# A chunked recurrent attention with two MLPs on one core: loads, filler products and small steps of the opening in another order

## The chip, the cores and the metric

The kernel runs on one core of a Trainium2 chip. The metric is the device time of one execution in microseconds (us). Engines run side by side and meet at semaphores: TensorE multiplies, VectorE and ScalarE do elementwise work, GpSimd a triangular solve per cycle, SyncE issues most DMAs.

## The reference

Three stages follow each other. The first is a recurrence over 768 steps with a 48x48 state for each of 32 (batch, head) pairs; the others are MLPs on 3072 tokens.

```python
k_n = k / (norm(k) + 1e-06)
for t in range(S):
    y[:, :, t] = q_t @ state
    v_old = state^T k_t
    state += beta_t * outer(k_t, v_t - v_old)
x = y as [3072, 384]
x = maximum(x @ w_in, 0) ** 2 @ w_out          # w_in 384x2048
h = maximum(maximum(x @ w1, x @ w2), x @ w3)    # 384x768 each
out = h @ w_out2
```

## The kernel before

The recurrence is cut into 12 chunks of 64 steps; two chunks form a cycle, six cycles in all. In a chunk the Gram products k·k (`kk`, line 551) are scaled by the row norms and beta, a triangular system is solved in 31 steps (`substitute`, lines 112 and 118), and products with its inverse and with the state give the chunk's outputs (`x_block`, `g_block`, `f_d`, `su`, `first_y`/`second_y`/`y`, `k_s`, `qk`; lines 551 to 695). The first solve (chunks 0 and 1) runs on VectorE, later ones on GpSimd.

The opening does cycle 0 alone, since nothing else can start before its outputs are the MLP's input. After it the loop runs `UPS + LAG` units; unit n is one of 16 hidden blocks of 128 of cycle i. In a unit TensorE does `up(n)` (nine products of 512 columns into one bank), then `down(n-2)` (nine more); between them the next cycle's attention pieces stand at half-unit numbers h (0 to 31), by the table `FIRST_PLAN` for cycle 0 and `LATER_PLAN` for the others. ScalarE does relu, VectorE the square `sq`, ScalarE its rounded half `sq_hi`, VectorE the rest `sq_lo`. All products of the MLPs are three products of split operands (`three_products`, lines 75, 76, 79). The weights of the first MLP come in eight pieces (`load_piece`), each split by `split_high` on ScalarE and `split_low` on VectorE (line 888), in the opening and in cycle 0's units.

Each engine works through its own list in written order, so a wait holds all that is behind it. SyncE's list (lines 404 to 440) is the order of the loads: k of chunks 0 and 1, the rows of k for the second cycle's norms, k of chunks 2 and 3, q, v, the rows again in another layout, the weights. Two groups of products in TensorE's opening have no reader: three on `kz` behind step 8 of the solve (line 738, six records) and eight on `win` before the loop (line 755). Their results are overwritten.

The norms of cycle i take squares, sums, a root and eight small VectorE instructions (`norms`, line 870). In the opening, `square_sums` (line 1140) does 32 small ScalarE instructions with an accumulator for the second and again for the third cycle's rows.

Of the kernel before, what the change touches and what calls it, by code (L numbers as in the profile page):

```python
# [40 lines left out]
FC = 4  # L41
# [7 lines left out]
Plan = namedtuple("Plan", "inverse turned x_even kk_even gx_even kk_odd blocks ks_even fd_even y_even ks_odd fd_odd y_odd squares sums root norms")  # L49
FIRST_PLAN = Plan(13, 14, 15, 5, 17, 8, 16, 17, 19, 21, 23, 25, 27, 27, 28, 30, 31)  # L50
LATER_PLAN = Plan(2, 4, 4, 5, 7, 8, 9, 10, 12, 15, 18, 20, 23, 24, 25, 27, 30)
LATE_NORMS = 2
NORMS_AT = 26
# [72 lines left out]
def build(nc, qT, kT, kn, vn, beta, w_in, w_out, w1, w2, w3, w_out2, out):  # L126
# [85 lines left out]
    def his_before(i):  # L212
        return sum(len(pieces[j][1]) for j in range(i))
# [5 lines left out]
    with ExitStack() as ctx:  # L219
        bank = ctx.enter_context(nc.psum_tensor("psum", [P, 8, TT], F32))  # L220
        s = named({name: ctx.enter_context(nc.semaphore(name)) for name in (
            "units_ready kz_zero kd_zero kt_zero kg_zero qa_zero fz_zero nz_zero sw_zero mask_ready "
            "qa1_zero kt23_zero rows_squared beta_in rows_in0 rows_late0 rows_in1 rows_in2 rows_in ssq_ready root_ready norm_link c_ready cs_in "
            "kz_in kd_in kt1_in kt2_in kt3_in kg_in q_in q1_in kn_in v_in "
# [105 lines left out]
        def _(sp):  # L330
# [76 lines left out]
            load_k_first(1)  # L407
            sp.dma_start(rows_of[1][:], kn[1]).then_inc(s.rows_in1, 16)
            load_k_first(2)
# [121 lines left out]
        def _(pe):  # L531
# [83 lines left out]
            def g_block(c, b):  # L615
                pe.wait_ge(s.xt_ready, 2 * (c + 1))
                pe.wait_ge(s.fz_ready, c // 2 + 1)
                if c > 1:
                    pe.wait_ge(s.s_ready, 2 * c)
                for p in range(PAIRS):  # L620
                    for h in range(2):
                        last = g_product(c, b, p, h)
                last.then_inc(s.g_done, 1)
# [46 lines left out]
            def second_y():  # L670
                pe.wait_ge(s.y_ready, 2)
                pe.wait_ge(s.w_ready, 4)
                for at in (3, 2, 0, 1):
                    for u in range(at, PAIRS, BP):
                        for h in range(2):
                            last = y_product(1, u, h, slice(0, P))
                    if at == 2:
                        last.then_inc(s.y67_done, 1)
                last.then_inc(s.y_done, 1)
# [54 lines left out]
            first_qk(0, 0)  # L734
            pe.wait_ge(s.cg_ready, 2)
            pe.wait_ge(s.dve_link, 2 + 4 * 24)
            for _ in range(3):
                nc.tensor.matmul(bank[:, 2, :], d.kz[:, 0:2, :].rearrange("p u t -> p (u t)"), d.kz[:, 0:8, :].rearrange("p u t -> p (u t)"), start=True, stop=True)
            x_block(0, 2)
            x_block(1, 3)  # L740
            g_block(0, 2)
            f_d(0)
            g_block(1, 3)
            pe.wait_ge(s.sw_zero, 1)
            su(0)
            first_y()
            first_qk(1, 2)
            k_s(1)
            f_d(1)
            second_y()  # L750
            su(1)
            pe.wait_ge(s.wt_hi, his_before(1))
            w = main["win0"][0]
            for _ in range(8):
                nc.tensor.matmul(bank[:, 1, :], w[:, 0, 0:P], w[:, 0, :], start=True, stop=True)

# [90 lines left out]
        def _(dve):  # L847
# [17 lines left out]
            def sums(i):  # L865
                dve.wait_ge(s.rows_squared, i - 2)
                nc.vector.reduce_sum(d.ssq[:, tile_cols(i)], rows_of[i][:], AX_X).then_inc(s.ssq_ready, 1)
# [96 lines left out]
            def attention(i, h):  # L964
                a, g = i + 1, i + 2
                if a > LAST:
                    return
                ca, cb, at = 2 * a, 2 * a + 1, plan_of(i)
                if i == 0 and h == LATE_NORMS:
                    norms(2)  # L970
# [76 lines left out]
            take_blocks(1)  # L1047
            first_take_qk(0, 0, (0,))
            take_fd(0)
            first_take_qk(0, 0, (1,))  # L1050
# [4 lines left out]
            first_take_qk(1, 2, (1,))  # L1055
            take_fd(1)
            dve.wait_ge(s.y_done, 2)
            dve.wait_ge(s.y_ready, 3)
# [7 lines left out]
            split_x(0)  # L1066
            split_low(1, 0, FC)
            take_su(1)

# [44 lines left out]
        def _(act):  # L1114
# [20 lines left out]

            def square_sums(i):
                act.wait_ge(rows_in[i], 16)
                for u in range(UNITS):
                    at = i * UNITS + u
                    ins = nc.scalar.activation(rows_of[i][:, u, :], rows_of[i][:, u, :], ACT.Square, accum_out=d.ssq[:, at:at + 1])  # L1140
                ins.then_inc(s.ssq_ready, 1)

            def square_rows(i):
                act.wait_ge(s.rows_in, 16 * (i - 2))
                nc.scalar.activation(rows_of[i][:], rows_of[i][:], ACT.Square).then_inc(s.rows_squared, 1)
# [88 lines left out]
            root(0)  # L1234
            square_sums(1)
            root(1)
# [3 lines left out]
            split_high(0)  # L1240
            square_sums(2)
            root(2)
            take_x(0, 2)
# [3 lines left out]
            keep_left(1)  # L1247
            take_g(1, 3)
            first_take_y()
            split_high(1)  # L1250
            load_kg(4)
# [100 lines left out]
```

## Time and profile before

| what | us |
|---|---|
| median of three runs | 891.19 (890.81 to 891.24) |
| the profiled execution | 890.73 |
| its span, first to last instruction | 888.9 |
| TensorE busy in the span | 838.3 (94%) |
| VectorE busy | 453.9 (51%) |
| ScalarE busy | 310.6 (35%) |
| GpSimd busy | 245.9 (28%) |

The profiled execution's 890.73 is the span and 1.83 around it. Lines of the timeline give start, duration, engine, line, what was written from what, a count and in brackets the idle time before and what ended it. A product of 512 columns is shown longer than the distance to the next one, since products overlap; distances count. A product with f32 operands has two records. The granted clock is given as a share of 2.4 GHz: 1.00 or, at 1.2 GHz, 0.50.

### The profile page before, as it was taken

How to read it: one execution, taken by the hardware profiler on the slowest of the kernel's cores; microseconds unless marked ns; L12 is line 12 of the kernel's file. 1: busy time of each engine (PE TensorE's matmuls, PEld its weight loads, DVE VectorE, ACT ScalarE, POOL GpSimd, SP SyncE). 2: the span in 40 equal slices, each digit the busy share in tenths (PEclk: the TensorE clock that was granted, in tenths of full speed). 3: DMA queues.
4: the chain of work that ended last, by engine and by line, in shares of the span. 5: the costliest groups of instructions: out<-in, count | busy, mean ns of one | idle time of the engine just before them, and what ended most of it. 6: DMA issues, size and time to landing. Idle time of an engine off the chain costs nothing.

```text
span 888.9 us, 22550 instructions
## 1 busy us (share of the span) xinstructions
PE 838.3 (94%) x9930; PEld 704.7 (79%) x9930; DVE 453.9 (51%) x676; ACT 310.6 (35%) x668; POOL 245.9 (28%) x362
## 2 busy tenths in 40 slices
PE   2577999899999999999999999999999999999998
PEld 2366878778877887788878888878989888898988
DVE  6976688766556655665455444343232232313231
ACT  7753453352235223522352335331222221212211
POOL 4088059418801880188000006220000000000000
PEclk8577999999999999999999999999999999999999
DMA  9818224314221422131212071120200101020001
GB/s 223 194 40 179 64 67 133 64 56 116 70 59 56 115 70 61 56 90 42 60 47 82 17 190 36 54 71 1 71 1 27 44 10 63 1 72 1 35 1 36
DMA packets 43938, 59.46 MB, mean 67 GB/s; under 512 B 8448, under 2 KB 28160, under 8 KB 43840
## 3 DMA queue, kind: packets, MB, share of 16 engines
q1 hardware_dynamic: 41664, 53.99, 22.7%
q10 hardware_dynamic: 2176, 4.03, 1.6%
q8 instruction: 78, 1.28, 0.6%
q14 instruction: 20, 0.16, 0.1%
HBM read 47.28 MB, written 9.44 MB: 64 GB/s over the span
## 4 chain that ended last, share of the span: by engine, by line
PE 85%; DVE 8%; issue 3%; ACT 2%; DMA 1%; ACTq 0%; POOL 0%; SPq 0%; DVEq 0%; POOLq 0%
PE psum L75 25%; PE psum L79 24%; PE psum L76 24%; PE psum L654 2%; PE psum L551 2%; PE psum L695 2%; PE psum L648 1%; PE psum L592 1%; DVE sq L1076 1%; DVE wout L888 1%; PE psum L602 1%; DVE sol_f L118 1%; PE psum L597 1%; PE psum L577 1%; DVE x_lo L1064 1%
## 5 line engine op out<-in xcount | busy, mean ns | idle before, releaser
L1076 DVE TENSOR_TENSOR sq<-relu 128x512 f32<-128x512 f32 x96 | 75.3, 785 | 121.9 <-ACT relu L1277 121.5
L79 PE MATMUL psum<-x_lo,wb 128*128 128x512 f32 x324 | 126.1, 389 | 0.0
L76 PE MATMUL psum<-x_hi,wb 128*128 128x512 f32 x324 | 126.1, 389 | 0.0
L75 PE MATMUL psum<-x_hi,wb 128*128 128x512 f32 x324 | 126.0, 389 | 0.0
L1277 ACT ACTIVATE relu<-psum 128x512 f32<-128x512 f32 x96 | 57.4, 598 | 184.1 <-PE psum L79 184.0
L75 PE MATMUL psum<-x_hi,win 128*128 128x512 f32 x288 | 116.0, 403 | 4.8 <-ACT relu L1277 4.7
L75 PE MATMUL psum<-sq_hi,wout 128*128 128x512 f32 x288 | 115.3, 400 | 1.4 <-DVE sq_lo L1081 1.0
L79 PE MATMUL psum<-x_lo,win 128*128 128x512 f32 x288 | 113.4, 394 | 3.3 <-DVE x_lo L1064 3.3
L76 PE MATMUL psum<-x_hi,win 128*128 128x512 f32 x288 | 113.0, 392 | 0.0
L79 PE MATMUL psum<-sq_lo,wout 128*128 128x512 f32 x288 | 112.6, 391 | 0.0
L76 PE MATMUL psum<-sq_hi,wout 128*128 128x512 f32 x288 | 112.6, 391 | 0.0
L118 POOL TENSOR_TENSOR sol_f<-sol_f,sol_tmp 128x31 f32<-128x31 f32 (+15 forms) x155 | 105.1, 678 | 12.1
L112 POOL TENSOR_TENSOR sol_tmp<-sol_b,sol_f 128x31 f32<-128x31 f32 (+15 forms) x155 | 86.3, 557 | 51.4 <-DVE sol_b L903 39.5
L1081 DVE TENSOR_TENSOR sq_lo<-sq,sq_hi 128x512 fp32r<-128x512 f32 x96 | 72.1, 751 | 52.8 <-ACT sq_hi L1284 52.8
L1284 ACT ACTIVATE sq_hi<-sq 128x512 fp32r<-128x512 f32 x96 | 60.6, 631 | 90.1 <-DVE sq L1076 85.7
L1101 DVE TENSOR_TENSOR ab_t<-a_t,psum 128x512 f32<-128x512 f32 x36 | 24.8, 688 | 129.3 <-PE psum L79 129.3
L1308 ACT ACTIVATE h_hi<-h_t 128x512 fp32r<-128x512 f32 x36 | 22.8, 632 | 151.7 <-DVE h_t L1104 151.7
L79 PEld LDWEIGHTS psum<-x_lo,wb 128*128 128x128 f32 x324 | 60.8, 188 | 12.6
L76 PEld LDWEIGHTS psum<-x_hi,wb 128*128 128x128 f32 x324 | 60.8, 188 | 12.5
L75 PEld LDWEIGHTS psum<-x_hi,wb 128*128 128x128 f32 x324 | 60.8, 188 | 12.5
L75 PEld LDWEIGHTS psum<-x_hi,win 128*128 128x128 f32 x288 | 54.4, 189 | 17.8 <-ACT relu L1277 5.9
L79 PEld LDWEIGHTS psum<-x_lo,win 128*128 128x128 f32 x288 | 54.5, 189 | 16.3 <-DVE x_lo L1064 4.5
(134 smaller groups left out, 1291.9 us busy)
## 6 DMA issues: line engine op xcount, KB each, us to landing
qa<-in_qT SPq DMA_DIRECT2D x24, 192.0 KB, 3.9
v_t<-in_vn SPq DMA_DIRECT2D x12, 384.0 KB, 3.5
nz<-in_kn SPq DMA_DIRECT2D x24, 192.0 KB, 4.6
x2T<-x SPq DMA_DIRECT2D x6, 768.0 KB, 4.2
x_raw<-x2T SPq DMA_DIRECT2D x6, 768.0 KB, 4.4
out_dram<-o_t SPq DMA_DIRECT2D x24, 192.0 KB, 1.9
kz<-in_kT SPq DMA_DIRECT2D x22, 192.0 KB, 3.7
raw_wb<-in_w SPq DMA_DIRECT2D x18, 192.0 KB, 4.2
```

Source lines behind the costliest of these rows:

```text
L75: nc.tensor.matmul(out, lhs_hi, rhs_hi, start=first, stop=False)
L76: nc.tensor.matmul(out, lhs_lo, rhs_hi, start=False, stop=False)
L79: return nc.tensor.matmul(out, lhs_hi, rhs_lo, start=False, stop=last)
L112: taken.append(linked(ops.tensor_tensor(tmp, b[:, 0:r, r:r + 1].broadcast_to(shape), f[:, r:r + 1, c0:c1].broadcast_to(shape), ALU.mult)))
L118: new = ops.tensor_tensor(f[:, 0:r, c0:c1], f[:, 0:r, c0:c1], tmp, ALU.subtract)
L551: last = nc.tensor.matmul(out_at, mine, k if b == 0 else mine.unsqueeze(1).broadcast_to([64, 2, HALF]), start=True, stop=True)
L1076: nc.vector.tensor_tensor(d.sq[:], d.relu[:], d.relu[:], ALU.mult).then_inc(s.sq_ready, 1)
L1081: nc.vector.tensor_tensor(d.sq_lo[n % NH][:], d.sq[:], d.sq_hi[n % NH][:].bitcast(F32), ALU.subtract).then_inc(s.sqlo_ready, 1)
L1101: nc.vector.tensor_tensor(m2.ab_t[f % 2][:], m2.a_t[f % 2][:], pb(f)[:, 1, :], ALU.max).then_inc(s.ab_ready, 1)
L1277: nc.scalar.activation(d.relu[:], ph, ACT.Relu).then_inc(s.relu_ready, 1)
L1284: nc.scalar.activation(d.sq_hi[n % NH][:], d.sq[:], ACT.Copy).then_inc(s.sqhi_ready, 1)
L1308: nc.scalar.activation(m2.h_hi[:, f, :], m2.h_t[f % 2][:], ACT.Copy).then_inc(s.hhi_ready, 1)
```

## The change

SyncE's list: the second cycle's rows of k are loaded in two halves, the second behind the first chunk's Gram products, and everything behind them waits for the second chunk's (`kk_done` 2). TensorE's list: products without a reader (`warm`) stand in eight pairs between steps of the first solve, and in groups of three to six between the later blocks of the opening; the old groups go. ScalarE: the third cycle's squares are one instruction (`square_rows(2)`) in place of 32, its `root` and `split_high(1)` stand elsewhere. VectorE: it sums these squares in a gap of the opening (`sums(2)`), does `split_low(1)` before the last copy of the opening, and moves `take_su(1)` (the state after chunk 1) to half-unit 1 and the third cycle's norms from half-unit 2 to 4. The tables move the last output product of cycle 0 from half-unit 27 to 28 with its sums from 28 to 29, and in later cycles squares, sums, root and norms from 24, 25, 27, 30 to 22, 24, 26, 28.

```diff
-FIRST_PLAN = Plan(13, 14, 15, 5, 17, 8, 16, 17, 19, 21, 23, 25, 27, 27, 28, 30, 31)
-LATER_PLAN = Plan(2, 4, 4, 5, 7, 8, 9, 10, 12, 15, 18, 20, 23, 24, 25, 27, 30)
-LATE_NORMS = 2
+FIRST_PLAN = Plan(13, 14, 15, 5, 17, 8, 16, 17, 19, 21, 23, 25, 28, 27, 29, 30, 31)
+LATER_PLAN = Plan(2, 4, 4, 5, 7, 8, 9, 10, 12, 15, 18, 20, 23, 22, 24, 26, 28)
+STATE_AT, LATE_NORMS = 1, 4
...
             load_k(0)
             load_k_first(1)
-            sp.dma_start(rows_of[1][:], kn[1]).then_inc(s.rows_in1, 16)
+            sp.dma_start(rows_of[1][:, units(0), :], kn[1, :, units(0), :]).then_inc(s.rows_in1, 16)
+            sp.wait_ge(s.kk_done, 1)
+            sp.dma_start(rows_of[1][:, units(1), :], kn[1, :, units(1), :]).then_inc(s.rows_late1, 16)
+            sp.wait_ge(s.kk_done, 2)
             load_k_first(2)
...
             first_qk(0, 0)
-            pe.wait_ge(s.cg_ready, 2)
-            pe.wait_ge(s.dve_link, 2 + 4 * 24)
-            for _ in range(3):
-                nc.tensor.matmul(bank[:, 2, :], d.kz[:, 0:2, :].rearrange("p u t -> p (u t)"), d.kz[:, 0:8, :].rearrange("p u t -> p (u t)"), start=True, stop=True)
+            pe.wait_ge(s.cg_ready, 4)
+            pe.wait_ge(s.wt_hi, his_before(1))
+
+            def warm(n, b):
+                w = main["win0"][0]
+                for _ in range(n):
+                    nc.tensor.matmul(bank[:, b, :], w[:, 0, 0:P], w[:, 0, :], start=True, stop=True)
+
+            for r in range(10, 2, -1):
+                pe.wait_ge(s.dve_link, 4 + 4 * (HALF - 1 - r))
+                warm(2, 7)
+            pe.wait_ge(s.solved, 2)
+            warm(5, 7)
             x_block(0, 2)
             x_block(1, 3)
             g_block(0, 2)
+            warm(4, 7)
             f_d(0)
             g_block(1, 3)
+            warm(3, 7)
...
             k_s(1)
+            warm(4, 5)
             f_d(1)
+            warm(6, 0)
             second_y()
             su(1)
-            pe.wait_ge(s.wt_hi, his_before(1))
-            w = main["win0"][0]
-            for _ in range(8):
-                nc.tensor.matmul(bank[:, 1, :], w[:, 0, 0:P], w[:, 0, :], start=True, stop=True)
+            warm(4, 1)
...
+                if i == 0 and h == STATE_AT:
+                    take_su(1)
                 if i == 0 and h == LATE_NORMS:
                     norms(2)
...
             first_take_qk(0, 0, (0,))
+            sums(2)
             take_fd(0)
...
             take_fd(1)
+            split_low(1, 0, FC)
             dve.wait_ge(s.y_done, 2)
...
             split_x(0)
-            split_low(1, 0, FC)
-            take_su(1)
...
-            square_sums(1)
+            second_square_sums()
             root(1)
...
             split_high(0)
-            square_sums(2)
-            root(2)
+            square_rows(2)
             take_x(0, 2)
...
             take_g(1, 3)
+            root(2)
+            split_high(1)
             first_take_y()
-            split_high(1)
```

SyncE's first loads, with the semaphores they wait for: before,

```order
L404 DMA beta_all<-in_beta 128x6x32
L335 DMA kz<-in_kT 48x2x512 [waits kz_zero]
L335 DMA kz<-in_kT 48x2x512
L348 DMA kz_first<-in_kT 48x2x512 [waits kt_zero]
L348 DMA kz_first<-in_kT 48x2x512
L408 DMA rows_first<-in_kn 128x1536
L348 DMA kz_first<-in_kT 48x2x512 [waits kt23_zero]
```

and now (`kk_done` counts finished Gram products of a chunk):

```order
L335 DMA kz<-in_kT 48x2x512 [waits kz_zero]
L335 DMA kz<-in_kT 48x2x512
L348 DMA kz_first<-in_kT 48x2x512 [waits kt_zero]
L348 DMA kz_first<-in_kT 48x2x512
L408 DMA rows_first<-in_kn 128x768
L410 DMA rows_first<-in_kn 128x768 [waits kk_done]
L348 DMA kz_first<-in_kT 48x2x512 [waits kt23_zero,kk_done]
```

The rows of k went from one load to two, and both the second half and all later loads stand behind a wait.

TensorE from the last Gram products to the loop (`win` is the first weight piece, read by the products without a reader): before,

```order
L564 MATMUL psum<-qa,kz 64x64 x32
L738 MATMUL psum<-kz 128x512 x3
L597 MATMUL psum<-f,cg 32x32 x64
L602 MATMUL psum<-fz,f 32x32 x32
L648 MATMUL psum<-d_t,fz 64x48 x32
L602 MATMUL psum<-fz,f 32x32 x32
L695 MATMUL psum<-sw,nz 48x48 x32
```

and now:

```order
L567 MATMUL psum<-qa,kz 64x64 x32
L744 MATMUL psum<-win 128x512 x21
L600 MATMUL psum<-f,cg 32x32 x64
L605 MATMUL psum<-fz,f 32x32 x32
L744 MATMUL psum<-win 128x512 x4
L651 MATMUL psum<-d_t,fz 64x48 x32
L605 MATMUL psum<-fz,f 32x32 x32
L744 MATMUL psum<-win 128x512 x3
L698 MATMUL psum<-sw,nz 48x48 x32
```

Where three products stood ahead of `x_block`, 21 stand, and four and three more stand between the blocks behind it.

VectorE from the end of the opening into the loop (lines 888/901 are weight splits, 962/975 the state, 873 to 880 and 886 to 893 the norms): before,

```order
L1059 COPY x_raw<-psum 48x12x64
L1064 TENSOR_TENSOR x_lo<-x_raw,x_hi 128x512 x3
L888 TENSOR_TENSOR wout<-raw_wout,wout 128x384 x4
L962 TENSOR_TENSOR sw<-sw,psum 48x768 x2
L1076 TENSOR_TENSOR sq<-relu 128x512
L1081 TENSOR_TENSOR sq_lo<-sq,sq_hi 128x512
L1076 TENSOR_TENSOR sq<-relu 128x512
L873 TENSOR_SCALAR norm_all<-norm_all 128x32
```

and now:

```order
L901 TENSOR_TENSOR wout<-raw_wout,wout 128x384 x4
L1076 COPY x_raw<-psum 48x12x64
L1081 TENSOR_TENSOR x_lo<-x_raw,x_hi 128x512 x3
L1091 TENSOR_TENSOR sq<-relu 128x512
L1096 TENSOR_TENSOR sq_lo<-sq,sq_hi 128x512
L975 TENSOR_TENSOR sw<-sw,psum 48x768 x2
L1091 TENSOR_TENSOR sq<-relu 128x512
L1096 TENSOR_TENSOR sq_lo<-sq,sq_hi 128x512
L1091 TENSOR_TENSOR sq<-relu 128x512
L886 TENSOR_SCALAR norm_all<-norm_all 128x32
```

The split went ahead of the copy, the state behind the first `sq_lo`, and the norms from the second `sq` to the third.

## Rows read from the trace of the kernel before

**Rows 1.** Windows view: stretch, length, busy us by engine, clock, DMA share, GB/s.

```profile
90.00:171.00 81.00, 76.60 (x1394) 63.45 (x1393) 63.11 (x72) 36.24 (x66) 43.12 (x66) 1.00 0.29 80
```

**Rows 2.** Timeline of TensorE: start, us, line, operation, count, idle time before.

```profile
8.10 2.05 PE L551 MATMUL psum<-kz 64*32 64x64 f32 x128 [8.10 <-DMA kz<-in_kT]
...
9.90 1.44 PE L551 MATMUL psum<-kz_first 64*32 64x64 f32 x95
...
17.05 2.04 PE L551 MATMUL psum<-kz_first 64*32 64x64 f32 x128 [5.71 <-issue]
...
26.81 2.04 PE L551 MATMUL psum<-kz_first 64*32 64x64 f32 x128 [7.72 <-issue]
...
44.62 2.32 PE L597 MATMUL psum<-f,cg 32*32 32x32 f32 x128
...
48.07 1.18 PE L602 MATMUL psum<-fz,f 32*32 32x32 f32 x41 [0.29 <-issue]
```

**Rows 3.** DMA queues on the page: packets, MB, share of 16 engines.

```profile
q8 instruction: 78, 1.28, 0.6%
```

**Rows 4.** Timeline of VectorE around the first solve.

```profile
17.84 1.23 DVE L897 TENSOR_TENSOR cg<-psum,c_all 128x1024 f32<-128x1024 f32 x1 [4.98 <-PE psum L551]
...
21.05 0.19 DVE L112 TENSOR_TENSOR relu<-sol_b,sol_f 128x31 f32<-128x31 f32 x1
...
42.44 1.97 DVE L909 STREAM_TRANSPOSE f<-sol_f 128x1024 f32<-128x1024 f32 x1
```

**Rows 5.** Timeline of ScalarE, 19 to 40 us.

```profile
20.02 3.71 ACT L1152 ACTIVATE d_t<-v_t,norm_all 128x48 f32<-128x48 f32 x16
...
29.61 3.39 ACT L1133 ACTIVATE cg<-psum,c_all 128x64 f32<-128x64 f32 x16 [5.87 <-DVE c_all L1041]
...
36.69 1.78 ACT L1126 ACTIVATE win<-raw_win 128x512 fp32r<-128x512 f32 x3
```

**Rows 6.** Windows view, one stretch under the weight loads.

```profile
34.00:44.00 10.00, 7.80 (x64) 4.69 (x60) 9.97 (x55) 10.00 (x69) 1.45 (x2) 0.50 0.99 235
```

**Rows 7.** Windows view: after the wait at 80 us; the eight norms.

```profile
83.90:89.00 5.10, 5.05 (x12) 3.98 (x13) 4.39 (x12) 2.79 (x6) 4.47 (x9) 0.50 1.08 265
...
85.01:87.77 2.76, 2.76 (x8) 2.17 (x7) 2.50 (x9) 2.19 (x4) 2.37 (x6) 0.50 1.05 260
```

**Rows 8.** Timeline of TensorE: state updates and outputs, opening and loop.

```profile
54.75 2.80 PE L695 MATMUL psum<-sw,nz 128*48 128x48 f32 x64 [0.41 <-DVE sw L953]
...
66.60 3.68 PE L654 MATMUL psum<-qa,sw 128*64 128x64 f32 x64 [2.15 <-DVE sw L953]
...
135.38 2.08 PE L654 MATMUL psum<-qa,sw 128*64 128x64 f32 x64 [0.45 <-DVE qa L929]
...
137.27 1.64 PE L695 MATMUL psum<-sw,nz 128*48 128x48 f32 x64
```

**Rows 9.** Chain that ended last, 76 to 83 us: start, us, what.

```profile
76.39 3.50 DVE wout L888 x4
...
81.89 0.87 DVE sq L1076
```

**Rows 10.** Timeline of VectorE, the last copy of the opening.

```profile
70.32 0.96 DVE L1059 COPY x_raw<-psum 48x768 f32<-48x768 f32 x1 [3.87 <-PE psum L654]
```

**Rows 11.** Timeline of ScalarE, the first relu of the loop.

```profile
76.98 0.60 ACT L1277 ACTIVATE relu<-psum 128x512 f32<-128x512 f32 x1 [2.65 <-PE psum L79]
```

**Rows 12.** Timeline of TensorE, the first product of the sixth hidden block.

```profile
102.26 0.39 PE L75 MATMUL psum<-x_hi,win 128*128 128x512 f32 x1
```

**Rows 13.** Timeline of VectorE: one split without, one beside a GpSimd solve.

```profile
93.41 1.89 DVE L888 TENSOR_TENSOR win<-raw_win,win 128x512 fp32r<-128x512 f32 x3
...
135.16 2.85 DVE L888 TENSOR_TENSOR win<-raw_win,win 128x512 fp32r<-128x512 f32 x3
```

**Rows 14.** Timeline of TensorE, the output product of chunk 3.

```profile
158.44 2.09 PE L654 MATMUL psum<-qa,sw 128*64 128x64 f32 x64 [2.34 <-DVE qa L929]
```

**Rows 15.** Timeline of TensorE, first block after the second loop cycle.

```profile
260.34 0.50 PE L79 MATMUL psum<-x_lo,win 128*128 128x512 f32 x1 [1.64 <-DVE x_lo L1064]
```

More of the change, by code:

```diff
@@ L222, in build @@
             "units_ready kz_zero kd_zero kt_zero kg_zero qa_zero fz_zero nz_zero sw_zero mask_ready "
-            "qa1_zero kt23_zero rows_squared beta_in rows_in0 rows_late0 rows_in1 rows_in2 rows_in ssq_ready root_ready norm_link c_ready cs_in "
+            "qa1_zero kt23_zero rows_squared beta_in rows_in0 rows_late0 rows_in1 rows_late1 rows_in2 rows_in ssq_ready root_ready norm_link c_ready cs_in "
             "kz_in kd_in kt1_in kt2_in kt3_in kg_in q_in q1_in kn_in v_in "
@@ L865, in sums @@
             def sums(i):
-                dve.wait_ge(s.rows_squared, i - 2)
+                dve.wait_ge(s.rows_squared, i - 1)
                 nc.vector.reduce_sum(d.ssq[:, tile_cols(i)], rows_of[i][:], AX_X).then_inc(s.ssq_ready, 1)
@@ L1134, in take_kk, with second_square_sums @@
                 ins.then_inc(s.cg_ready, 1)
[L1136 to L1140, printed above, removed]
+            def second_square_sums():
+                for c, landed in enumerate((s.rows_in1, s.rows_late1)):
+                    act.wait_ge(landed, 16)
+                    for u in range(PAIRS):
+                        at = UNITS + c * PAIRS + u
+                        ins = nc.scalar.activation(rows_of[1][:, c * PAIRS + u, :], rows_of[1][:, c * PAIRS + u, :], ACT.Square,
+                                                   accum_out=d.ssq[:, at:at + 1])
                 ins.then_inc(s.ssq_ready, 1)
             def square_rows(i):
-                act.wait_ge(s.rows_in, 16 * (i - 2))
+                if i == 2:
+                    act.wait_ge(s.rows_in2, 16)
+                else:
+                    act.wait_ge(s.rows_in, 16 * (i - 2))
                 nc.scalar.activation(rows_of[i][:], rows_of[i][:], ACT.Square).then_inc(s.rows_squared, 1)
```

## The prediction

> **What bounds the kernel now.** I read the windows first: from 90 us on TensorE is busy 76.6 of 81 us at the full clock, granted 1.00, 2.4 GHz [rows 1], and the page's slices stay full to the end. There only what stops TensorE counts. The opening, up to the loop's first relu, is a chain through all engines; I read it by the chain of waits and each engine's timeline.
>
> It first breaks in the Gram products. TensorE does 128 + 95 records from 8.10 and stops with all operands landed; it goes on at 17.05, does 128 records, stops to 26.81, and so on, with idle time "issue" that no semaphore ended [rows 2]. The stops come every 128 records (128 weight loads, 128 products), and the queue named instruction moved 78 packets of 1.28 MB, 16 KB each, and 78 x 256 is TensorE's count of some 20,000 instructions [rows 3]. So I read a stop as a block of 256 instructions not yet fetched. The block that went on at 17.05 was asked for, as I read it, when the block before it was entered, 95 records into the first chunk, at 9.4: 7.65 us behind full data queues. The stop at 48.07, with the queues empty, began its wait the same way 24 records into `x_block` [rows 2], at 45.0: 3.05 us. VectorE waited 4.98 us for the first stop before its second scaling at 17.84; the solve runs from 21.05 and its result is turned at 42.44 [rows 4].
>
> **The change, part by part** (before, then now, in us of the span).
>
> *Hold.* Ahead of the hold stand the loads that landed by 9.9 and half the rows. With 3.05 as the quiet price the block would be there at 12.45; half the rows still move until about 11, so I take 13.0, nearer the quiet row than the full one. The last 33 records take 0.77: second chunk done 17.82, now 13.8. Ends: 13.2, and no gain at all. The solve's 21.4 us do not change, so its end moves from 42.41 to 38.4 and the inverse from 44.4 to 40.4. Its norms need the second rows' root 2.5 us in, now 19.5; the 32 squares of 0.225 can run in halves from about 11 and 14 and end at 18.2, so the later half costs nothing; without that cover, its delay one for one.
>
> *What is queued behind the hold.* SyncE issues from 13.9, one per 0.47. v is the seventh load; 4 x 192, 2 x 192 and 384 KB at 235 GB/s [rows 6] from 15.9 land it at 22.6, against 20.0. ScalarE then needs 3.7 for v, twice 3.39 for the scalings (their constants come at 25.5 now, 29.6 before) and 1.78 for the first weight piece [rows 5]: 34.9 instead of 38.5. This frees the 21 products ahead of `x_block`. At the half clock one takes 0.43, at the full 0.23; the clock was low there before. The products that began on a low clock at 83.9 ran at 0.50 for 5.1 us before it rose [rows 7]. With 5.0 here, 11.7 at 0.43 and 9.3 at 0.23 end at 42.0. So `x_block` starts at 41.9 (44.62 before), 1.5 later than its operand; ends 40.4 and 43.9 (all at the half clock). The removed groups cost nothing before: the three ended when the inverse was ready, the eight ran during the last DMA.
>
> *The next stop.* The loads kept the queues full (share 0.99 [rows 6]) until 44 and rested 30 to 34; that rest goes to the front, so they still end at 44 to 45. The block that `g_block` needs is asked for at 41.9: 45.0 if quiet, 46.4 with half the rest of the loads ahead, which I take (48.07 before); end 49.4. So `g_block` ends at 47.4, not 49.25: the hold's 4.0 are down to 1.9.
>
> *Opening behind it.* The filler products are there for the clock. At the half clock `su` took 2.80 and `second_y` 3.68, at the full 1.64 and 2.08 [rows 8]. At the full clock, which I expect with TensorE busy most of the time, `f_d(0)` gives 1.0, `su(0)` 1.1 and the blocks up to `k_s` 0.7; half of `second_y`, on which the last DMA waits, gives 1.0. The rest to the loop, VectorE 1.2 to 1.9 per step, stays. 1.9 + 1.0 + 1.1 + 0.7 + 1.0 is 5.7, and 0.2 for `x_lo`: relu 0 ends 5.9 earlier. The groups of 4, 3, 4 and 6 fit waits of 1.2 to 2.1 at 0.23 each (0.7 to 1.4). `sums(2)`, 1.75, fits VectorE's wait of 3.2 for `f_d(0)`; the one square instruction replaces 7.3 of ScalarE that nothing waited for. `split_low(1)` took 3.5 in the chain with two state adds behind it, and `sq` began only at 81.89 [rows 9]; now it fits the 3.87 that VectorE waited ahead of the last copy [rows 10], and if not, its excess up to 1 us hides under the DMA.
>
> *Loop, units 0 to 4.* Relu 0 ended at 77.58 [rows 11] and unit 5 began at 102.26 [rows 12]: 24.7. Before, TensorE waited 4.0 for the split and the state, and the products after it ran 12 in 5.1 us at 0.50 instead of 0.23 each [rows 7], 2.4 lost. Now, from relu 0: `sq`, `sq_hi`, `sq_lo` to 2.4, the state to 4.35, `sq` 1 to 5.2, ScalarE's piece 2 to 7.55, relu 2 to 8.2, `sq` 2 to 9.05, then the norms, 2.76 [rows 7], to 11.8, `sq_lo` 2 to 12.6, a scaling 1.23 to 13.85, and `split_low(2)`. That split takes 1.89 alone and 2.85 beside a solve [rows 13]; the solve on GpSimd ends 14.7 in, so 2.5: 16.4. Unit 4 needs this piece, and TensorE, without it, would come there at 12.6: a new wait of 3.8. Unit 4, one Gram block 1.45 and `down(2)` then put unit 5 at 21.95, 2.7 better. But a wait of 4.0 lowered the clock before, so I take the same 2.4 off: 0.3 better. Ends 0 and 5.
>
> The Trainium skill, page "SBUF — State Buffer", section "Who interferes with whom", says that a VectorE instruction with two SBUF inputs contends with a GpSimd instruction that reads SBUF. The two splits agree, and it speaks against this change, which brings more of the loop beside the solve; by the price alone, 1.89, the forecast would be 0.6 lower, and by the price beside a solve throughout 0.4 higher.
>
> *Moved steps.* The output product of chunk 3 waited 2.34 for VectorE [rows 14]; with `up(14)` ahead of it 0.45 is left, but its outputs reach the next cycle's input 2 later and stop unit 16 by some 0.85: 1.2 better (0 to 2). After cycles 1 and 2 the first block waited for `x_lo`, 1.64 by the row and 1.8 by the products' distance [rows 15], because the norms ran first; at half-unit 28 they meet a unit with room. Twice 1.8: 3.6 (0 to 3.7).
>
> **Sum.** 5.9 + 0.3 + 1.2 + 3.6 = 11.0. The profiled execution's 890.73 becomes 879.7; it lies 0.46 under the median, so I forecast 880.2.
>
> **Rivals.**
> *The clock holds and the fetches are quiet.* A wait of 2.3 ahead of chunk 3's output [rows 14] left the clock at 1.00, so 3.8 may too. Then 2.4 in the loop and 1.5 at `g_block` come on top: 876.3. Against it: the 4.0 that lowered it. 28%.
>
> *The fillers do not hold the clock.* Between waits TensorE was busy before too, and the clock fell twice in the opening. At the half clock the 3.8 above go, and the groups overrun their waits by some 0.5: 884.5. 14%.
>
> *The hold frees nothing.* If the stop at 11.3 has another cause than the full queues, the second chunk still ends at 17.8 and every held load is 4 later: fillers to 46, the queues full to 49, `g_block` at 51.3 instead of 47.4: 884.1. For it: I see the fetch only through counts. Against it: the stop at 48.07 was 0.29, those under full queues 5.7 and 7.7 [rows 2]. 8%.
>
> The Trainium skill, page "Runtime: NRT & Kernel Launch", section "Instruction fetch mechanics", says that instructions come in blocks of 256 by a DMA queue of the engine and that crossing a block is mostly hidden. By that rule this rival is the case, 884.1; the trace agrees on the 256 and not on hidden.
>
> *Slower: the fetch becomes the bound.* From `x_block` to `second_y` TensorE passes five or six more blocks, with 42 fillers in place of 11 among them. From 17.05 to 26.81 one took 9.8 [rows 2] where the quiet price is 3.05. Two more such stops cost 13.5 and the sum is slower: 893.7. It decides from the point where the held loads last beyond 52; by their bytes they end at 45. 3%.
>
> **How the numbers follow.** Forecast 45%, holding clock 28%, no clock 14%, no hold 8%, slower 3%, 2% elsewhere. The forecast's own range is 878 to 882.5. With the rivals beside it, and the better ends of the hold, the fetch and the fillers (0.6, 1.4 and 1.5, partly one after the other) on the low side, 8 in 10 lie from 873.5 to 885.5. A measurement here tells about 0.2%, 1.8 us, from no change: every case but one is faster by more, so faster 0.95, same 0.02, slower 0.03.
>
> **What would show it.** Right: second scaling on VectorE near 13.8; `x_block` near 41.9 behind fillers; relu 0 ending near 71.7; a wait of some 3.8 before unit 4's first product with VectorE's split as its releaser and a granted clock of 0.50 behind it; no wait for `x_lo` after cycles 1 and 2. Wrong: a second scaling still near 17.8, or a granted clock of 0.50 from `su(0)` to `su(1)`, or stops of 5 us marked "issue" behind `x_block`.

## The result, and the profile after

Four executions of the changed kernel took 881.46 us by the median (879.50 to 882.80), four of the kernel before 891.22 (890.81 to 891.97): a ratio of 0.9888, interval 0.9865 to 0.9911. The forecast was 880.2, the range 873.5 to 885.5. The profiled execution of the changed kernel is the longest of its four, 882.8 with a span of 881.0. These few executions spread by 1 us for the kernel before and by 3 for this one; with the later runs counted in, both spread more (889.5 to 895.1 before, 879.5 to 888.9 now), so one execution does not settle a difference of 2 us.

The total came out as forecast; the way to it did not. I compare the two spans by the ends of relus (relu n is the nth hidden block's, counted from 0):

| stretch | before | after | gain forecast | gain |
|---|---|---|---|---|
| start to relu 0 | 77.58 | 77.55 | 5.9 | 0.0 |
| relu 0 to 5 | 27.52 | 24.78 | 0.3 | 2.7 |
| relu 5 to 13 | 49.58 | 50.86 | 0 | -1.3 |
| relu 13 to 16 | 18.36 | 16.15 | 1.2 | 2.2 |
| relu 16 to 48 | 179.03 | 174.79 | 3.6 | 4.2 |
| relu 48 to the end | 536.86 | 536.87 | 0 | 0.0 |
| span | 888.9 | 881.0 | 11.0 | 7.9 |

**The opening gained nothing.** The next rows are TensorE's timeline of the changed kernel (start, us, line, operation, count, idle time before); they answer to [rows 2, 8].

```profile
13.47 0.46 PE L554 MATMUL psum<-kz_first 64*32 64x64 f32 x33 [1.54 <-issue]
...
37.14 7.75 PE L744 MATMUL psum<-win 128*128 128x512 f32 x21 [4.67 <-ACT win L1141]
44.82 2.21 PE L600 MATMUL psum<-f,cg 32*32 32x32 f32 x128
47.32 0.31 PE L605 MATMUL psum<-fz,f 32*32 32x32 f32 x8 [0.29 <-ACT f L1186]
48.56 1.07 PE L605 MATMUL psum<-fz,f 32*32 32x32 f32 x56 [0.92 <-issue]
49.56 1.89 PE L744 MATMUL psum<-win 128*128 128x512 f32 x4
...
55.59 1.65 PE L698 MATMUL psum<-sw,nz 128*48 128x48 f32 x64 [0.23 <-DVE sw L966]
...
65.22 0.33 PE L651 MATMUL psum<-d_t,fz 64*64 64x48 f32 x6 [1.33 <-issue]
...
67.69 2.08 PE L657 MATMUL psum<-qa,sw 128*64 128x64 f32 x64 [0.56 <-DVE sw L966]
```

The hold did its work: the stop in the second chunk's Gram products fell from 5.71 to 1.54. VectorE's timeline (as [rows 4]) shows the second scaling at 14.05 and the inverse turned from 38.67, 3.8 earlier than before:

```profile
14.05 1.23 DVE L910 TENSOR_TENSOR cg<-psum,c_all 128x1024 f32<-128x1024 f32 x1 [1.20 <-PE psum L554]
...
38.67 2.04 DVE L922 STREAM_TRANSPOSE f<-sol_f 128x1024 f32<-128x1024 f32 x1
```

But `x_block` starts at 44.82, not earlier than before. Ahead of it stand 21 fillers, which began when ScalarE had split the first weight piece. ScalarE's timeline (as [rows 5]) tells why so late: v landed at 25.2, not 22.6.

```profile
25.29 3.71 ACT L1172 ACTIVATE d_t<-v_t,norm_all 128x48 f32<-128x48 f32 x16 [6.67 <-DMA v_t<-in_vn]
28.91 6.58 ACT L1148 ACTIVATE cg<-psum,c_all 128x64 f32<-128x64 f32 x32
35.18 1.86 ACT L1141 ACTIVATE win<-raw_win 128x512 fp32r<-128x512 f32 x3
```

The windows view of the changed kernel (stretch, length, busy us of TensorE, its weight loads, VectorE, ScalarE, GpSimd, then granted clock, DMA share, GB/s) shows the loads filling the queues to 46, where I had them end at 44 to 45 [rows 6]; `g_block`'s stop ended 2.2 later than forecast, at 48.56:

```profile
42.00:44.00 2.00, 2.00 (x8) 1.63 (x7) 2.00 (x2) 0.00 (x0) 1.66 (x2) 0.76 1.11 185
44.00:46.00 2.00, 2.00 (x78) 1.57 (x79) 1.94 (x3) 0.00 (x0) 1.62 (x5) 1.00 1.00 268
46.00:48.00 2.00, 1.35 (x74) 1.12 (x67) 1.66 (x1) 1.87 (x4) 1.61 (x6) 1.00 0.15 49
```

From the end of the first `g_block` to relu 0's end it then took 27.9, against 28.3 before. `su(0)` fell to 1.65 and `second_y` to 2.08 [rows 8], but groups of fillers stand in the chain that ended last (start, us, what), and a stop for instructions:

```profile
49.63 1.82 PE psum L744 x4
...
61.36 1.12 PE psum L744 x4
...
63.89 1.33 issue
```

**The loop gained more.** Unit 5 began 21.95 after relu 0 (24.7 before [rows 12]). That is the forecast's time before it took off 2.4 for the clock; with them it was 24.35. The wait ahead of unit 4 is shorter than forecast, and a second one, for the keys of chunk 5, stands behind it. TensorE's and ScalarE's timelines:

```profile
92.23 0.50 PE L75 MATMUL psum<-x_hi,win 128*128 128x512 f32 x1 [1.48 <-DVE win L901]
95.90 1.48 PE L554 MATMUL psum<-kg 64*32 64x64 f32 x128 [1.32 <-DMA kg<-in_kT]
99.50 0.39 PE L75 MATMUL psum<-x_hi,win 128*128 128x512 f32 x1
...
120.96 0.92 PE L595 MATMUL psum<-sw,kz 64*64 64x48 f32 x38 [1.82 <-issue]
...
156.56 2.08 PE L657 MATMUL psum<-qa,sw 128*64 128x64 f32 x64
```

```profile
76.95 0.60 ACT L1297 ACTIVATE relu<-psum 128x512 f32<-128x512 f32 x1 [2.26 <-PE psum L79]
```

The granted clock stayed at 1.00 behind the two waits, but fell to 0.50 behind the stop in `k_s`:

```profile
90.00:96.00 6.00, 3.19 (x24) 2.00 (x30) 5.30 (x11) 1.23 (x2) 0.00 (x0) 1.00 0.82 152
96.00:104.00 8.00, 8.00 (x157) 6.78 (x158) 3.40 (x6) 3.71 (x7) 0.00 (x0) 1.00 0.12 36
121.50:124.90 3.40, 3.40 (x25) 2.70 (x17) 0.95 (x1) 3.31 (x6) 2.78 (x8) 0.50 0.58 184
```

The wait ahead of chunk 3's output is gone [rows 14] (the row at 156.56 has none), and so are those for `x_lo` after cycles 1 and 2 [rows 15]: TensorE's timeline shows none from 246 to 266 and from 335 to 356, where the kernel before has 1.64 each time.

### The profile page after: what moved, and what is told of

Read it like the earlier page. It is cut to its first block, busy times and chain, and to the rows that moved or that the text cites. A ratio compares the mean times of both kernels' runs of the same rounds, so it can differ in the third digit from the quotient of the medians.

```text
span 881.0 us, 22546 instructions
## 1 busy us (share of the span) xinstructions
PE 840.3 (95%) x9958; PEld 705.2 (80%) x9958; DVE 454.0 (52%) x677; ACT 304.5 (35%) x605; POOL 247.3 (28%) x362
## 4 chain that ended last, share of the span: by engine, by line
PE 92%; DMA 3%; ACT 2%; issue 1%; DVE 1%; SPq 0%; ACTq 0%; POOL 0%; DVEq 0%; POOLq 0%
PE psum L75 27%; PE psum L79 26%; PE psum L76 26%; PE psum L657 2%; PE psum L554 2%; PE psum L698 2%; PE psum L651 2%; PE psum L595 1%; PE psum L744 1%; PE psum L605 1%; PE psum L580 1%; PE psum L600 1%; DMA v_t<-in_vn 1%; DMA kg<-in_kT 1%; ACT cg L1148 1%
## 5 line engine op out<-in xcount | busy, mean ns | idle before, releaser
L118 POOL TENSOR_TENSOR sol_f<-sol_f,sol_tmp 128x31 f32<-128x31 f32 (+15 forms) x155 | 103.3, 666 | 12.2
L112 POOL TENSOR_TENSOR sol_tmp<-sol_b,sol_f 128x31 f32<-128x31 f32 (+15 forms) x155 | 89.5, 577 | 50.8 <-DVE sol_b L916 38.9
L75 PEld LDWEIGHTS psum<-sq_hi,wout 128*128 128x128 f32 x288 | 54.0, 188 | 14.5 <-DVE sq_lo L1096 1.4
```

What stands on the lines that cost most here:

```text
L75: nc.tensor.matmul(out, lhs_hi, rhs_hi, start=first, stop=False)
L112: taken.append(linked(ops.tensor_tensor(tmp, b[:, 0:r, r:r + 1].broadcast_to(shape), f[:, r:r + 1, c0:c1].broadcast_to(shape), ALU.mult)))
L118: new = ops.tensor_tensor(f[:, 0:r, c0:c1], f[:, 0:r, c0:c1], tmp, ALU.subtract)
```

## The experiments

All were timed in five rounds beside the kernel before, whose medians there were 891.47 to 892.08. "x_block" is its start, "g ends" the end of the first `g_block`, relu 0 its end, all three in one profiled execution. In these the first Gram product starts between 7.99 and 8.75, so differences of some 0.5 at relu 0 tell nothing.

| kernel | x_block | g ends | relu 0 | median | ratio, interval |
|---|---|---|---|---|---|
| before | 44.62 | 49.25 | 77.58 | 891.22 | |
| change | 44.82 | 49.63 | 77.55 | 881.46 | 0.9888 (0.9865 to 0.9911) |
| change again | 42.59 | 49.11 | 77.73 | 884.55 | 0.9919 (0.9893 to 0.9945) |
| no front fillers | 40.34 | 49.91 | 78.89 | 883.57 | 0.9906 (0.9886 to 0.9925) |
| no hold | 46.62 | 50.33 | 77.23 | 883.78 | 0.9921 (0.9905 to 0.9937) |
| tables only | 44.73 | 49.18 | 77.79 | 887.07 | 0.9951 (0.9936 to 0.9966) |
| loop moves only | 44.98 | 50.15 | 78.11 | 890.35 | 0.9987 (0.9972 to 1.0002) |
| pieces held | 44.23 | 47.93 | 76.47 | 882.18 | 0.9893 (0.9873 to 0.9913) |
| pieces held, no front fillers | 40.30 | 45.48 | 74.92 | 881.63 | 0.9880 (0.9864 to 0.9896) |
| pieces held, early fillers | 44.31 | 48.01 | 77.40 | 881.45 | 0.9877 (0.9861 to 0.9894) |
| no later groups | 43.45 | 49.50 | 76.54 | 884.28 | 0.9923 (0.9900 to 0.9946) |
| held, no filler at all | 40.79 | 45.98 | 75.23 | 881.38 | 0.9880 (0.9860 to 0.9900) |
| held, two groups | 41.11 | 46.29 | 75.82 | 882.42 | 0.9892 (0.9876 to 0.9909) |
| held, split first | 40.60 | 45.75 | 74.73 | 882.49 | 0.9883 (0.9861 to 0.9905) |

**1. Without the front fillers.** My first theory was that the fillers in front of `x_block` had eaten the hold's gain.

```diff
-            for r in range(10, 2, -1):
-                pe.wait_ge(s.dve_link, 4 + 4 * (HALF - 1 - r))
-                warm(2, 7)
-            pe.wait_ge(s.solved, 2)
-            warm(5, 7)
             x_block(0, 2)
```

> The changed kernel without the 21 small products that stand ahead of the first x_block; the waits on the scales and on the first split weight stay. Theory: the hold does bring the solve 3.8 us forward (inverse whole at 40.70 instead of 44.4), but x_block starts only at 44.82 because the fillers, which cannot begin before ScalarE's split of the first weight piece ends at 37.0, run to 44.82 in front of it. Without them x_block starts between 40.7 and 41.2, and the first relu ends 2 to 4 us earlier than 76.95 (some of the 4 us is given back, since x_block, g_block and the first f_d then run at half clock): 877.5 to 879.5 by the median against 881.46. Rival: the fillers are what holds the clock behind them; without them the half clock lasts through f_d(1) and su(1), the first relu ends where it did or up to 1.5 us later, and the time is 881 to 883. Second rival: TensorE stops for instructions sooner, at a fetch that now falls on x_block or g_block, and x_block's gain of 4 shrinks to the stop's rest at g_block, with the first relu under 1 us earlier.

The theory fell: 883.57, and relu 0 later, not earlier. The stop that took the gain is the second rival's, the later relu 0 the first one's. TensorE's timeline:

```profile
40.34 3.46 PE L600 MATMUL psum<-f,cg 32*32 32x32 f32 x122 [8.68 <-DVE f L917]
...
48.74 1.17 PE L605 MATMUL psum<-fz,f 32*32 32x32 f32 x35 [4.16 <-issue]
```

`x_block` came 4.5 earlier, and TensorE then stood 4.16 in `g_block` until 48.74, where the changed kernel went on at 48.56. The block ended 0.3 later, and at a clock of 0.50 until 58 relu 0 became 1.3 later. So the fillers hid under the next stop; the stop was the bound.

**2. Without the hold.**

```diff
-            sp.wait_ge(s.kk_done, 1)
             sp.dma_start(rows_of[1][:, units(1), :], kn[1, :, units(1), :]).then_inc(s.rows_late1, 16)
-            sp.wait_ge(s.kk_done, 2)
             load_k_first(2)
```

> The changed kernel without the two holds: the second half of the second chunk's rows and every load behind it are issued at once, as before. Theory: TensorE's stop behind the second chunk's Gram products is 5 to 6 us again, the solve ends 3.5 to 4 later (inverse at 44.2 to 44.7), but v lands 2 to 4 us sooner, ScalarE reaches its weight split by 34, the fillers run beside the solve, and x_block starts at 44.5 to 45.5, within 0.7 of the 44.82 of the changed kernel: the time is the same within 1 us (880.5 to 882.5). Rival (the prediction's own step: the hold is worth 3.8 at x_block): x_block 3 to 4 later than in the changed kernel and 884.5 to 886.

```profile
17.60 2.04 PE L552 MATMUL psum<-kz_first 64*32 64x64 f32 x128 [6.13 <-issue]
...
46.62 2.21 PE L598 MATMUL psum<-f,cg 32*32 32x32 f32 x128
49.13 1.20 PE L603 MATMUL psum<-fz,f 32*32 32x32 f32 x64 [0.29 <-ACT f L1184]
```

The early stop is back at 6.13 and `x_block` is 1.8 later than in the change, more than the theory's 0.7; but `g_block` meets no stop, the loads being over by 44.4, and relu 0 ends at 77.23, within 0.3 of the change. What the hold takes off the first stop comes back at `g_block`. The median, 883.78, lies between the theory and the rival, and as the change itself had 881.46 and 884.55 (run 8), it decides nothing.

**3 and 4. The tables alone, and the loop moves alone,** in the kernel before.

```diff
-FIRST_PLAN = Plan(13, 14, 15, 5, 17, 8, 16, 17, 19, 21, 23, 25, 27, 27, 28, 30, 31)
-LATER_PLAN = Plan(2, 4, 4, 5, 7, 8, 9, 10, 12, 15, 18, 20, 23, 24, 25, 27, 30)
+FIRST_PLAN = Plan(13, 14, 15, 5, 17, 8, 16, 17, 19, 21, 23, 25, 28, 27, 29, 30, 31)
+LATER_PLAN = Plan(2, 4, 4, 5, 7, 8, 9, 10, 12, 15, 18, 20, 23, 22, 24, 26, 28)
```

> The kernel before with the two tables of loop steps of the changed kernel and nothing else of it. Theory: the tables are worth what the two traces differ by from unit 13 on: 2.2 about unit 16, 1.6 between units 16 and 32, 1.7 between units 32 and 48, 5 to 6.4 in all: 884.8 to 886.2 against 891.2. Rival (the prediction's terms): 1.2 and 3.6, 886.4. Second rival: part of what is seen there belongs to the other phase in which the loop is entered, and the tables alone are worth under 4: above 887.2.

887.07 against 891.47, 4.4 less (interval of the ratio: 3.0 to 5.7). From relu 13 to 16 it gained 0.85 and from 16 to 48 3.6, beside the prediction's 1.2 and 3.6: its rival, and less than the traces of the whole change had suggested.

```diff
+                if i == 0 and h == STATE_AT:
+                    take_su(1)
...
             take_fd(1)
+            split_low(1, 0, FC)
...
-            split_low(1, 0, FC)
-            take_su(1)
...
-            first_take_y()
             split_high(1)
+            first_take_y()
```

> The kernel before with the moved steps alone: the low split of the second weight piece ahead of the last copy of x, its high split ahead of the first take of y, the second state product's take at the loop's first half unit, the late norms at the fourth; the opening's loads, fillers and the tables stay. Theory: the split is out of the way of the first square, the wait ahead of the second unit (4.0) goes, unit 5 starts 2.5 to 2.8 nearer to the first relu; as in the changed kernel the clock does not fall for it, and the time is 2 to 3.5 less than before, 887.7 to 889.2, unless the split lands on the copy in the opening, which has less of a gap here: then the first relu ends up to 1.5 later and the gain is 1 to 2. Rival (the prediction's term): the new wait ahead of unit 4 drops the clock, 2.4 are given back, and the time is within 0.5 of before.

890.35, with an interval that reaches from 2.5 better to 0.2 worse: the rival of the two, the prediction's own term. Its profiled execution, at 893.36 the longest of its twelve, shows the forecast loss: relu 0 to 5 took 27.17, 0.35 less than before, and unit 5 began 24.34 after relu 0. TensorE's wait ahead of unit 4, and the windows behind it:

```profile
94.15 0.80 PE L75 MATMUL psum<-x_hi,win 128*128 128x512 f32 x1 [2.83 <-DVE win L888]
```

```profile
93.00:100.00 7.00, 5.85 (x134) 4.52 (x137) 4.96 (x9) 1.47 (x3) 0.55 (x1) 0.53 0.43 82
```

**5 to 7. Weight pieces held.** The third and fourth piece are not split before 83, yet their loads are what fills the queues to 46. In all three runs they wait:

```diff
+            sp.wait_ge(s.g_done, 1)
             load_piece(2)
             sp.wait_ge(s.ssq_ready, 3)
+            sp.wait_ge(s.fd_done, 1)
             load_piece(3)
```

> The changed kernel with the loads of the third and fourth weight piece (768 KB each) held until the first g_block and the first f_d are done; fillers stay. In the changed kernel the data queues are full to 46.2, TensorE's stop inside g_block ends at 48.56, and without the front fillers, with x_block 4.5 earlier, at 48.74. Theory: two things stand there, each enough: the block of instructions is asked for when x_block's first products run (45.0 behind the fillers), and it comes no sooner than the data queues drain (46.2). Lifting the queues alone gives little: x_block at 44.4 to 44.9, the stop ends at 47.6 to 48.3, the first relu ends at most 1 earlier than 76.95, if the held loads do not stop TensorE behind f_d(0) or g_block(1) instead; in the loop's first units nothing changes, since the pieces are split at 83 and 87. Time within 1 of the changed kernel. Rival: only the queues matter, the stop is gone from g_block, and the first relu ends 1.5 to 3 earlier.

The front fillers stay. The rival was right on the stop in `g_block`, which is gone, and the theory on the rest: TensorE's timeline has a new stop in `su(0)`, under the held loads (DMA share 0.8 to 1.1 from 49 to 56).

```profile
44.23 2.21 PE L602 MATMUL psum<-f,cg 32*32 32x32 f32 x128
46.73 1.20 PE L607 MATMUL psum<-fz,f 32*32 32x32 f32 x64 [0.29 <-ACT f L1188]
...
56.48 0.20 PE L700 MATMUL psum<-sw,nz 128*48 128x48 f32 x1 [2.15 <-issue]
```

Relu 0 ended 1.1 earlier, and the median is within 1 of the change's first. With the same hold and the front fillers taken out as in run 1:

> As the run before (the third and fourth weight piece held), and without the 21 fillers ahead of x_block. Theory: now both are lifted: x_block starts at 40.3 to 40.7, its block boundary is crossed at 41.2 to 41.5, the next block comes 3 to 4 later instead of 7.5, g_block's stop ends at 44 to 45.3 instead of 48.56; half clock from 35 to about 55 gives back 1.5 to 2.5, and the first relu ends 1.5 to 3 earlier than 76.95. Time 878.5 to 880.5. Rival: the stop's end is set neither by the queues nor by when it is asked for, but comes at 48.5 here too, as without the fillers alone: no gain, and half clock makes the first relu 1 to 2 later.

```profile
40.30 3.46 PE L602 MATMUL psum<-f,cg 32*32 32x32 f32 x122 [8.33 <-DVE f L919]
...
43.71 1.77 PE L607 MATMUL psum<-fz,f 32*32 32x32 f32 x58
```

```profile
42.00:44.00 2.00, 2.00 (x91) 2.00 (x87) 1.97 (x3) 1.70 (x3) 1.83 (x1) 1.00 0.00 0
```

The last two numbers show the queues idle. The clock of 1.00 does not fit the rows: `x_block` took 3.46 here as in run 1 at 0.50, and 2.21 in the change.

The theory held for the opening, not for the time (881.63 for 878.5 to 880.5). The two together do what neither did: `g_block` runs without a stop and ends at 45.48, 4.2 earlier than in the change, and relu 0 2.6 earlier (fillers alone out: 1.3 later; pieces alone held: 1.1 earlier). The hold's 3.8 were there all along, behind two things of which each was enough; runs 10 to 12, with the same two lifted, have relu 0 at 74.7 to 75.8. By the end only 0.5 is left of it in the profiled execution of run 6: its clock fell from 118.7 for 6.8, behind the `k_s` stop, and from relu 5 to 13 it took 52.5.

The third replaces the eight pairs by eight products on the first keys, which need no split weight:

```diff
+            pe.wait_ge(s.cg_ready, 2)
             for r in range(10, 2, -1):
                 pe.wait_ge(s.dve_link, 4 + 4 * (HALF - 1 - r))
-                warm(2, 7)
+                nc.tensor.matmul(bank[:, 2, :], d.kz[:, 0:2, :].rearrange("p u t -> p (u t)"), d.kz[:, 0:8, :].rearrange("p u t -> p (u t)"), start=True, stop=True)
+            pe.wait_ge(s.cg_ready, 4)
+            pe.wait_ge(s.wt_hi, his_before(1))
             pe.wait_ge(s.solved, 2)
             warm(5, 7)
```

> As the first of these runs (pieces held), with the eight front pairs replaced by eight products of the first chunk's keys (as in the kernel before, two records each), which wait for the solve's steps alone and not for ScalarE's split of the weight; the last five stay behind the solve. Theory: the eight run between 33 and 38 beside the solve, the five end by 41, x_block starts at 40.7 to 41.5, the next block of instructions is asked for there and comes by 44.5, g_block ends by 46 and the clock is full from 41 to 45 on; the first relu ends 3 to 4.5 earlier than 76.95 and the time is 876.5 to 878.5. Rival: the fetch is late again because the remaining loads (the third cycle's rows, the second chunk's q and v, the second piece) alone fill the queues to 43: the stop ends at 46 to 47 and the first relu 1.5 to 2.5 earlier.

```profile
33.49 9.74 PE L748 MATMUL psum<-kz 128*128 128x512 f32 x16 [2.33 <-DVE sol_f L118]
42.66 1.72 PE L743 MATMUL psum<-win 128*128 128x512 f32 x5
44.31 2.21 PE L602 MATMUL psum<-f,cg 32*32 32x32 f32 x128
```

A miss: the eight products, two records each, took 9.74, more than the 7.75 of the 21 before, `x_block` came no sooner than in run 5, and relu 0 ended at 77.40. Its median, 881.45, is as good as the others' all the same. In its profile no clock fell in the loop (relu 5 to 13 took 49.56); whether that is the reason is not shown.

**8. The change once more.**

> The changed kernel itself, unaltered, beside these runs on the same chip: 881 to 882, first relu ends 76.5 to 78, stop inside g_block ends 48 to 49.

The clock was at 1.00 under most of the front fillers here, and `x_block` came at 42.59, near the forecast 41.9. Relu 0 still ended at 77.73: `g_block` stopped to 47.40, sooner than expected, and the clock was at 0.50 from 46.1 to 52.9.

```profile
47.40 1.71 PE L605 MATMUL psum<-fz,f 32*32 32x32 f32 x56 [1.99 <-issue]
```

In the loop the clock fell at 97.3, behind waits of 1.51 and 2.05 at the places where the first profile had 1.48 and 1.32 and the clock held:

```profile
97.30:100.70 3.40, 3.40 (x100) 2.84 (x92) 1.82 (x2) 1.75 (x4) 0.00 (x0) 0.50 0.03 7
```

Relu 0 to 5 took 26.88 instead of 24.78, 0.7 of it the longer second wait. The length of the waits alone does not tell the two cases apart: in run 9, with the same loop, they were 1.67 and 1.94 and the clock held. The fall itself cost some 1.4; the change's ten executions spread from 879.5 to 888.9, and what makes the rest of that is not shown. The median, 884.55, missed the 881 to 882 expected.

**9 to 11. Without the later groups.** First from the change, the front fillers left:

```diff
             g_block(0, 2)
-            warm(4, 7)
             f_d(0)
             g_block(1, 3)
-            warm(3, 7)
...
             k_s(1)
-            warm(4, 5)
             f_d(1)
-            warm(6, 0)
             second_y()
             su(1)
-            warm(4, 1)
```

> The changed kernel without the five later groups of fillers (4, 3, 4, 6 and 4); the 21 in front stay. In the changed kernel the stretch from the end of the first g_block (49.6) to the first relu's end (77.55) takes 27.9, as long as the 28.3 of the kernel before, although its own products are faster; in its chain of waits the first group of four stands with 1.82 and the third with 1.12, the others lie beside VectorE or a transfer. Theory: the groups cost about what their clock gives back: without them 2.9 leaves the chain, TensorE's clock falls to half for one or two stretches between 50 and 72, and TensorE is still stopped for its next block at f_d(1); 27 to 28.5, time within 1 of the changed kernel. First rival: they hold the clock, and without them su, f_d and the y products run at half: 29.3 or more, and the time 1 to 3 longer. Second rival: they only stand in the way: 25.5 or less, and the time 2 to 3 shorter.

27.0 from the first `g_block`'s end to relu 0: the theory. The median, 884.28, is that of the repetition (884.55) and 2.8 above that of the first runs, so the time does not decide. The stop in `g_block` ended at 47.80, `su(0)` went back to 2.66 and the clock was at 0.50 from 47.1 to 57.3.

```profile
47.80 1.70 PE L605 MATMUL psum<-fz,f 32*32 32x32 f32 x56 [1.54 <-issue]
```

Then the same with the pieces held and the front fillers out:

> The changed kernel with the third and fourth weight piece held (as in the two runs with held pieces) and without any filler: neither the 21 in front nor the five groups. With held pieces and without the front fillers the first relu ended at 74.92, and three groups stood in its chain with 4.7. Theory (groups cost what they bring): the first relu ends at 74 to 75.5 and the time is 880.5 to 882. Rival one, clock: 76 or later, 882.5 or more. Rival two, only in the way: 71 to 72.5 and 877.5 to 879.5.

75.23 and 881.38: the theory again. With the pieces held, no median tells 42 fillers (882.18, run 5), the 21 later ones (881.63, run 6) and none apart. With the last two groups put back:

> As the run before it, but the two last groups (6 and 4), which lie beside VectorE's takes and the transfer of y, stay. Theory: they are hidden, and hold the clock for the end of the second y product and the first unit: the first relu ends up to 0.7 earlier than in the run without any filler. Rival: they bring TensorE's next block of instructions later, and the first relu ends 0.5 to 1.5 later than without any.

75.82, 0.6 later, as the rival said. But 0.4 of it was there at the first Gram product (8.75 and 8.37), and run 12, with the opening of run 10, ended relu 0 at 74.73: neither is shown.

**12. The wait ahead of unit 4.** From the kernel without fillers, the weight split ahead of the half unit's take:

```diff
+                if i == 0 and f - 1 in HIGH_AT:
+                    split_low(HIGH_AT[f - 1])
                 if n < UPS:
                     attention(i, 2 * f + 1)
-                if i == 0 and f - 1 in HIGH_AT:
-                    split_low(HIGH_AT[f - 1])
```

> The kernel with held pieces and without any filler, and in the first cycle VectorE's low split of a weight piece stands ahead of the second half unit's take (of the Gram products of a later chunk) in place of behind it. In the run without any filler the wait ahead of unit 4 was 1.79, for the split of 1.88 that stood behind a take of 1.23. Theory: the wait falls to 0.3 to 0.7, unit 5 comes 1.1 to 1.5 nearer to the first relu (23.95 there), and the time is about 1 under that run's 881.4, at 879.5 to 881. Rival: the take that now stands later is waited for by the next Gram products (kk of chunk 5), and the same time is lost there: unit 5 as before, 881 to 882.

The wait of 1.79 is gone, but in front of the next Gram products stands one of 3.01 for their keys, where run 10 had none:

```profile
94.02 2.06 PE L556 MATMUL psum<-kg 64*32 64x64 f32 x128 [3.01 <-DMA kg<-in_kT]
```

The clock fell at 93.6, unit 5 began 23.9 after relu 0 (21.1 in run 10, where the expectation's 23.95 is the end of relu 5), and the median is 882.49. Neither expectation named the load, which is what TensorE waited for here.

## Why the prediction was right, and where not

*Hold.* Right: the second chunk's products were forecast to end at 13.8 and ended at 13.9 (they went on at 13.47, not 13.0, and took less); the inverse was forecast at 40.4 and came at 40.7.

*What is queued behind the hold.* Wrong by 2.9 at `x_block`. v is the step: SyncE issued it at 18.04, where one issue per 0.47 from 13.9 gave 16.7 (the four key loads ahead of it alone took 2.99), and it landed at 25.2, not 22.6. ScalarE's chain behind it was as long as forecast, so the fillers began 2.2 late and took 7.75 instead of 7.1. Run 1 and the repetition show that this was not what cost the time.

*The next stop.* This is the failed step: 46.4 forecast, 48.56 measured. I had the loads end at 44 to 45 because the rest of 30 to 34 "goes to the front"; they ended at 46. And I priced the stop from when its block is asked for, 3.05 or a little more. Run 1 had `x_block` 4.5 earlier, and the block came at the same 48.7; runs 5 and 6, with the queues idle from 40, had no stop in `g_block`. In windows of 0.2 us the DMA share falls below a half at 46.2 in the change, 46.4 in run 1, 45.2 in run 8 and 45.4 in run 9, and TensorE went on 2.2 to 2.4 later each time (48.56, 48.74, 47.40, 47.80). So here the end of the loads set the end of the stop. That the stop is a fetch is still read from counts; that the loads cause it is what runs 5 and 6 show. A moved load is a moved collision: 3.8 won at the first stop were lost at the next. The Trainium skill, page "Runtime: NRT & Kernel Launch", section "Instruction fetch mechanics", says that crossing a block is mostly hidden: `g_block` in runs 5 and 6, with idle queues, agrees, and the stops of 4.16 (run 1), 5.71 (before) and 6.13 (run 2), which began under full ones, do not.

*Opening behind it.* Also failed: 4.0 were to come from the full clock and `x_lo`, 0.4 came. `su` and `second_y` had their full-clock times; but groups of 1.82 and 1.12 stood in the chain where I had put all four into waits, the clock was at 0.50 at 49.8 to 53.2, and stops of 1.33 (with a DMA share of 0.00) and 0.71 were left. By runs 9 and 10, what the groups win and cost is about equal.

*Loop, units 0 to 4.* Right in place and in the risk: 2.7 better, of which I took 2.4 as lost to the clock. With the loss unit 5 was forecast 24.35 after relu 0; it came at 24.02 in the repetition and 24.34 in run 4, where the clock fell, and at 21.95 in the first profile, where it did not. That 21.95 is also, to the hundredth, the forecast without the loss is luck: the wait was 1.48 and 1.32 at two places, not 3.8 at one, and the second, for the keys, was not in the sum. GpSimd's solve ended at 87.06, 9.5 after relu 0 and not 14.7, since relu 0 was late while the solve was not; so it was idle beside the split, which took 1.89 and not 2.5. The Trainium skill, page "SBUF — State Buffer", section "Who interferes with whom", says that a VectorE instruction with two SBUF inputs contends with a GpSimd instruction that reads SBUF; the trace agrees, with no such instruction and no delay.

*Moved steps.* Right: 4.8 forecast, 4.4 by run 3.

*Not forecast:* the stop in `k_s` at 119 was there before (at 122, 1.49 long, the clock 1.00 behind it); here it is 1.82 and the clock fell behind it, 1.3 lost.

So the forecast of 880.2 came near by luck, by errors that cancelled: 5.9 too much in the opening, some 3 too little behind it. The rival "the hold frees nothing" was nearest for relu 0 (75.6 by its price, 77.55 measured), though by another way: the hold freed 3.8, and the next stop took them. Runs 3 and 4 sum to 5.5 by the medians, the whole change gains 7.5 by its repetition and 9.8 by its first runs, with no gain at relu 0. Of the other 2 to 4, the profiles place 1.6 to 2.0 between relu 13 and 48, where the change gained 6.4, its repetition 6.1 and the tables alone 4.5; why stays open. Executions of one kernel differ by more than that. For the same reason no version is shown to beat the change: the best medians (881.4 with held pieces) lie inside its executions, although all are some 10 under the kernel before.

## What to carry to other kernels

A held load comes back later: ask which stop stands where the held bytes now move, and hold first what is needed last (here the pieces split at 83, loaded by 46). When a removal gains nothing, look for a second bound behind it and lift both in one run; each alone (1.3 worse, 1.1 better) hid the 2.6. Fillers meant to keep a clock up can stand in the chain like any other work (1.82 and 1.12 here). A total that comes out as forecast proves no term of the sum: compare stretch by stretch.

## What the runs showed that I had not expected

TensorE's next block of instructions was not late by a fixed price. In `g_block` it came 2.2 to 2.4 after the DMA share had fallen below a half, at 48.6 to 48.7 whether asked for at 45.0 or, by the prediction's way of counting, at 41.2, and at 47.4 and 47.8 where the loads ended sooner; with idle queues it held up nothing there. And behind waits at the same two places the granted clock was 1.00 in one execution of the change and 0.50 in another, so that one profile each cannot settle 2 us.
